# A fused attention, dense MLP and routed-expert kernel: four fixed slots for the expert that leads at 1024 tokens, run while the last group is routed

**Profile.** One profiled execution on the slowest core, in us unless ns is written; L12 is line 12 of the kernel. 1 busy time (PEld: TensorE's weight loads), 2 busy tenths in 40 slices (PEclk: granted clock), 3 DMA queues, 4 the chain that ended last, 5 costly groups with the idle time before them and its releaser, 6 DMA issues.

```text
span 592.2 us, 10442 instructions
## 1 busy us (share of the span) xinstructions
PE 539.6 (91%) x3285; PEld 446.5 (75%) x3286; DVE 258.6 (44%) x559; ACT 258.8 (44%) x561; POOL 97.0 (16%) x193
## 2 busy tenths in 40 slices
PE   3898989999999999999999996069999999999994
PEld 3777878888888888888888885057888887888883
DVE  4675865545432234323124326648122238852211
ACT  1776875556443324334333335046222247752211
POOL 3447690000000000200000200310121111122001
PEclk9998999999999999999999999568999999999998
DMA  8553633333100002100000420399311119810100
GB/s 266 170 157 119 184 93 110 90 90 107 37 0 1 0 2 50 23 0 1 0 1 1 121 94 1 74 322 394 103 53 37 49 46 329 291 36 23 35 18 23
DMA packets 23685, 52.54 MB, mean 89 GB/s; under 512 B 3551, under 2 KB 3759, under 8 KB 23648
## 3 DMA queue, kind: packets, MB, share of 16 engines
q1 hardware_dynamic: 20576, 44.91, 23.8%
q0 software_dynamic: 3072, 7.15, 3.8%
HBM read 44.71 MB, written 7.14 MB: 88 GB/s over the span
## 4 chain that ended last, share of the span: by engine, by line
PE 80%; DVE 5%; ACT 5%; DMA 4%; issue 3%; SPq 1%; POOL 0%; POOLq 0%; DVEq 0%; ACTq 0%
PE bank L575 75%; ACT bank L844 2%; PE bank L766 2%; DMA stage<-in_w_in 1%; DMA estage<-in_w 1%; PE bank L747 1%; DMA qd<-in_q 1%; ACT wexp L837 1%; PE bank L690 1%; PE bank L608 1%; DVE maxr L1032 1%; DVE wexp L1019 1%; DMA xg<-x_rows,gidx 1%; ACT vW L855 1%; DVE probn L1051 0%
## 5 line engine op out<-in xcount | busy, mean ns | idle before, releaser
L575 PE MATMUL bank<-x_hl,win_hi 128*128 128x512 f32 x384 | 118.4, 390 | 0.0
L1204 DVE SCALAR_TENSOR_TENSOR hexp<-hexp,bank 128x512 f32<-128x512 f32 x48 | 33.0, 687 | 142.7 <-ACT hexp L931 142.7
L575 PEld LDWEIGHTS bank<-x_hl,win_hi 128*128 128x128 f32 x384 | 71.9, 188 | 14.9
L929 ACT ACTIVATE hexp<-bank 128x512 f32<-128x512 f32 x48 | 28.7, 597 | 123.4 <-PE bank L575 123.4
L575 PE MATMUL bank<-wexp,xs_hi 128*128 (+1 forms) x240 | 78.8, 410 | 3.3 <-DVE xs_lo L1019 1.4
L575 PE MATMUL bank<-wout_hi,g_hi 128*128 128x512 f32 x192 | 76.1, 396 | 0.7 <-DVE g_lo L1019 0.7
L575 PE MATMUL bank<-wout_hi,g_lo 128*128 128x512 f32 x192 | 74.8, 390 | 0.0
L575 PE MATMUL bank<-wout_lo,g_hi 128*128 128x512 f32 x192 | 74.8, 390 | 0.0
L575 PE MATMUL bank<-x_hl,win_lo 128*128 128x512 f32 x192 | 74.8, 389 | 0.0
L575 PE MATMUL bank<-wexp,hs_hi 128*128 x240 | 58.5, 396 | 1.7 <-ACT hs_hi L837 1.7
L575 PEld LDWEIGHTS bank<-wexp,xs_hi 128*128 128x128 f32 x240 | 46.7, 196 | 15.8 <-issue 3.0
(11 more groups left out here) (153 smaller groups left out, 782.3 us busy)
## 6 DMA issues: line engine op xcount, KB each, us to landing
estage<-in_w SPq DMA_DIRECT2D x40, 512.0 KB, 6.2
vW<-in_v SPq DMA_DIRECT2D x24, 192.0 KB, 4.8
stage<-in_w_in SPq DMA_DIRECT2D x16, 256.0 KB, 2.8
stage<-in_w_out SPq DMA_DIRECT2D x16, 256.0 KB, 2.6
kT<-in_k SPq DMA_DIRECT2D x8, 400.0 KB, 6.1
x_rows<-xrow SPq DMA_DIRECT2D x3, 1026.0 KB
qd<-in_q SPq DMA_DIRECT2D x8, 384.0 KB, 6.8
vW<-vW SPq DMA_DIRECT2D x4, 240.0 KB
```

The costliest lines, as they stand in the source:

```text
L575: return pe.matmul(o, l, r, start=start, stop=stop, skip_group_check=True)
L929: act.activation(hexp[:, F % 2, :], HB[F % 2][:, :], ACT.Relu, scale=-1.0).then_inc(h_neg, 1)
L1204: dve.scalar_tensor_tensor(out=hexp[:, F % 2, :], in0=hexp[:, F % 2, :], scalar=-1.0, in1=HB[F % 2][:, :], op0=ALU.add, op1=ALU.max).then_ ...
```

**Old kernel.**

| | before |
|---|---|
| time, median of three | 593.6 us |
| profiled execution: its time, its span | 594.02 us, 592.2 us |
| TensorE matmul busy | 539.6 us (91%) |
| VectorE busy | 258.6 us (44%) |
| ScalarE busy | 258.8 us (44%) |
| GpSimd busy | 97.0 us (16%) |
| granted TensorE clock, mean | 0.969 |
| DMA moved | 52.54 MB |

**Reference program.**

```python
# attention: q, k, v are (2, 8, 768, 64); k_sum is the maximum and v_sum the mean over blocks of 32
scores = concat(where(|i - j| < 16, q k^T / 8, -1e9), q k_sum^T / 8 + log(32))
x = softmax(scores) @ concat(v, v_sum)          # to (1536, 512)
# dense MLP: w_in (512, 2048), w_out (2048, 512)
h = x @ w_in
x = where(h > 0, h, exp(min(h, 0)) - 1) @ w_out
# experts: w1 (8, 512, 1024), w2 (8, 1024, 512)
logits = x @ w_gate
e_idx = argmax(logits, axis=1)
gate_w = softmax(logits)[arange(N), e_idx]
eom = sigmoid(x @ w_output_gate)
for e in range(8):
    mask = e_idx == e
    out[mask] = gate_w[mask, None] * eom[mask, e, None] * (relu(x[mask] @ w1[e]) @ w2[e])
```

**Patch.** When two groups (1024 tokens) are routed, the expert with the largest count is chosen. Its first four tiles, places 0 to 511 of its list, become slots 0 to 3, whatever is routed later. Where it has fewer than 512 tokens by then, the missing ones are added to its running count, so that later tokens get places behind 511, and the empty places are masked. The list of places is loaded and the four slots' rows are gathered during the last units of the dense MLP. The rows of the last group go to a buffer of their own. TensorE takes the first slot's first layer directly after the last unit, with the last group's transposes and gate products between its chunks, and its ranks after the second slot's first layer. The chosen expert's `w2` is requested when the last unit's first product is done. VectorE works out the table between slots 0 and 1, over nine virtual experts: number 0 is the chosen expert from its fourth tile on, numbers 1 to 8 are the eight experts, with the chosen one's count set to zero. The guess that could be wrong, with its repeated load, is gone. The last unit's second product does its two passes on the high part before it waits for the low part.

```diff
-    SLOTS = N // P - 1 + NE
-    SL = SLOTS + 8
+    EARLY, NV = 4, NE + 1
+    SLOTS = EARLY + 2 * N // (3 * P) + 2 + NE
+    SL = SLOTS + 4
...
+            sp.wait_ge(scattered, (16 * (NG - 1) + DMA_START) * GT)
+            load_places()
             sp.wait_ge(x_ready, (NG - 1) * DC)
             sp.wait_ge(guess_ready, 1)
             e = sp.value_load(table[0:1, TN + 2:TN + 3], min_val=0, max_val=NE - 1)
             for i in W1_CHUNKS:
                 load_chunk(e, i, es_in)
...
-            sp.wait_ge(x_in[0], 16)
+            sp.wait_ge(l1_done, LAST)
             for i in W2_CHUNKS:
                 load_chunk(e, i, es_in)
+            rows_out(NG - 1)
...
+            pool.wait_ge(w_low, len(CHUNKS) - EARLY_IN)
+            pool.wait_ge(x2_out, 16 * (NG - 1) + DMA_START)
+            for u in range(EARLY):
+                if u == 0:
+                    pool.wait_ge(gi_first, 1)
+                else:
                     pool.wait_ge(gi_ready, u)
+                gather_early(u)
+            scatter_places(NG - 1)
...
+            def layer1_first():
+                for c in range(DC):
+                    pe.wait_ge(wsplit_lo, NECH + c + 1)
+                    if c in ROUTE_FIRST:
+                        for step in ROUTE_FIRST[c]:
+                            step(NG, XL)
+                    for hf in range(2):
+                        lo = c * FE + hf * 512
+                        for x, w in ((xs_hi, wexp_hi), (xs_hi, wexp_lo), (xs_lo, wexp_hi)):
+                            ins = mm(EH[hf][:, :], x[:, 0, c * P:(c + 1) * P], w[:, 0, lo:lo + 512],
+                                     c == 0 and x is xs_hi and w is wexp_hi, c == DC - 1 and x is xs_lo)
+                        if c == DC - 1:
+                            ins.then_inc(eh_done, 1)
...
+            ROUTE_FIRST = {2: [turn_row(0)], 3: [turn_row(1), logits(0)]}
+            ROUTE_REST = [turn_row(2), logits(1), turn_row(3), logits(2), logits(3)]
...
+                if F == LAST - 3:
+                    pe.wait_ge(x_in[0], 16)
+                    turn_x(0)
+                if F == LAST - 2:
+                    pe.wait_ge(x_in[1], 16)
+                    pe.wait_ge(xs_ready, 1)
+                    turn_x(1)
+                down(F)
+                if F + 2 < LAST:
+                    up(F + 2)
+
+            layer1_first()
+            for step in ROUTE_REST:
+                step(NG, XL)
             pe.wait_ge(relu_act, 1)
             pe.wait_ge(relu_dve, 1)
             turn_h()
+            for s in range(EARLY):
...
+                pe.wait_ge(xs_ready, s + 2)
+                pe.wait_ge(wsplit_lo, w1_split)
+                layer1(s + 1, half1)
+                if s == 0:
+                    ranks(NG, XL)
...
+            for s in range(EARLY):
+                if s == 0:
+                    pick_expert(NG)
+                if s == 1:
+                    count_tiles()
+                if s >= 2:
+                    now, then = next_experts(s)
+                for hf in range(2):
+                    dve.wait_ge(hs_high, 2 * s + hf + 1)
+                    at = slice(hf * 512, (hf + 1) * 512)
+                    low(hs_lo[:, at], ET[hf][:, :], hs_hi[:, at], hs_ready)
+                if s == 0:
+                    count_picks(NG)
+                    scale_rows(NG)
+                    split_weights(0, 0, W2_CHUNKS[2:3])
+                    find_places(NG)
+                    split_weights(0, 0, W2_CHUNKS[3:4])
+                if s == 1:
+                    make_table()
+                    dve.wait_ge(table_ready, 1)
+                    dve.wait_ge(idx_in, 32)
```

More of the change, by code:

```diff
@@ L175, in build_kernel @@
         idx_all = sb("idx_all", [P, NCOL], I32)
-        early = sb("early", [P, NE], F32)
+        cnt_e = sb("cnt_e", [P, NE], F32)
+        most = sb("most", [P, 1], F32)
+        cand_a = sb("cand_a", [P, NE], F32)
+        best_a = sb("best_a", [P, 1], F32)
+        pick_a = sb("pick_a", [P, NE], F32)
         guess = sb("guess", [P, 2], F32)
+        rem_e = sb("rem_e", [P, EARLY], F32)
+        pad_e = sb("pad_e", [P, EARLY], F32)
+        pad_n = sb("pad_n", [P, 1], F32)
+        pad_a = sb("pad_a", [P, NE], F32)
         next_of = sb("next_of", [P, SL], F32)
@@ L411, in _ @@
                 load_chunk(e, i, es_in)
+            sp.wait_ge(l1_done, LAST)
+            for i in W2_CHUNKS:
+                load_chunk(e, i, es_in)
             rows_out(NG - 1)
             sp.wait_ge(scattered, (16 * NG + DMA_START) * GT)
-            sp.dma_start(idx_all[:, :], idxd.rearrange("(p c) a -> p (c a)", c=NCOL)).then_inc(idx_in, 16)
+            sp.wait_ge(gi_first, 1)
+            sp.wait_ge(gi_ready, EARLY - 1)
+            load_places()
             sp.wait_ge(table_ready, 1)
[L419 to L424, removed]
-            sp.wait_ge(x_in[0], 16)
[L427 to L431, removed]
+            n_used = sp.value_load(table[0:1, TN + 1:TN + 2], min_val=1, max_val=NV)
+            with sp.Fori(1, NV) as j:
                 with sp.If(j < n_used):
@@ L529, in _, with scatter_places @@
             last_place = pool.to_reg(NCOL * P - 1)
[L530 removed]
+            last_token = pool.to_reg(N - 1)
+            def scatter_places(g):
                 pool.wait_ge(zero_in, 16)
[L532 removed]
+                pool.wait_ge(placed, g + 1)
                 for j in range(GT):
@@ L719, in down, with part @@
                     pe.wait_ge(w_low, CHUNK_OF["out", f] - EARLY_IN + 1)
[L720 to L724, removed]
+                passes = ((g_hi, wout_hi), (g_hi, wout_lo), (g_lo, wout_hi))
+                def part(j, some):
+                    for a, w in some:
                         ins = mm(ACC[j][:, :], a[:, F % 2, j * P:(j + 1) * P], w[:, f, :],
                                  f == 0 and a is g_hi and w is wout_hi, f == FC - 1 and a is g_lo)
-                ins.then_inc(l2_done, 1)
[L729 to L743, removed]
+                    return ins
+                if F == LAST - 1:
+                    pe.wait_ge(g_high, F + 1)
+                    for j in range(GT):
+                        part(j, passes[0:2])
+                    pe.wait_ge(g_ready, F + 1)
+                    for j in range(GT):
+                        ins = part(j, passes[2:])
+                else:
+                    pe.wait_ge(g_ready, F + 1)
+                    for j in range(GT):
+                        if f == 0 and g > 0:
+                            pe.wait_ge((row_act, row_dve)[j % 2], 2 * (g - 1) + j // 2 + 1 + START)
+                        ins = part(j, passes)
+                ins.then_inc(l2_done, 1)
             def turn_x(u):
@@ L777, in layer2 @@
                 return ins
[L779 to L789, removed]
+            ROUTE_FIRST = {2: [turn_row(0)], 3: [turn_row(1), logits(0)]}
+            ROUTE_REST = [turn_row(2), logits(1), turn_row(3), logits(2), logits(3)]
+            for F in range(LAST):
+                g, f = divmod(F, FC)
+                if g > 0 and f in ROUTE_PE:
+                    for step in ROUTE_PE[f]:
+                        step(g, XB)
+                if F == LAST - 3:
[11 more added lines that the diff above has]
+                step(NG, XL)
             pe.wait_ge(relu_act, 1)
@@ L792, in _ @@
             turn_h()
-            with pe.Fori(0, SLOTS + 1, RING) as s0:
+            for s in range(EARLY):
+                if s + 1 < EARLY:
+                    half1, w1_split = 0, NECH // 2 + NECH
+                else:
+                    pe.wait_ge(table_ready, 1)
+                    n = pe.value_load(table[0:1, TN:TN + 1], min_val=EARLY + 1, max_val=SLOTS)
+                    both = pe.value_load(table[0:1, s + TJ:s + TJ + 1], min_val=0, max_val=16 * NV)
+                    half1, w1_split, _ = weights_of(both // 16)
+                pe.wait_ge(xs_ready, s + 2)
[3 more added lines that the diff above has]
+                    ranks(NG, XL)
+                pe.wait_ge(x_in[(s + 2) % RING], (s + 2) // RING * 16 + 16)
+                turn_x((s + 2) % RING)
+                pe.wait_ge(y_sb, s + 1)
+                for f in range(FEC):
+                    pe.wait_ge(wsplit_lo, NECH + NECH // 2 + f // 2 + 1)
+                    if f % 4 == 0:
+                        pe.wait_ge(hs_high, 2 * s + (f // 4 + 1))
+                    layer2(s, 0, hs_hi, f)
+                pe.wait_ge(relu_act, s + 2)
+                pe.wait_ge(relu_dve, s + 2)
+                pe.wait_ge(hs_ready, 2 * s + 2)
+                turn_h()
+                for f in range(FEC):
+                    ins = layer2(s, 0, hs_lo, f)
+                ins.then_inc(slot_done, 1)
+            with pe.Fori(EARLY, SLOTS + 1, RING) as s0:
                 for u in range(RING):
@@ L921, in copy_rows, with next_experts, split_next, split_tile @@
                 for j in (0, 2):
-                    act.activation(xrow[:, j, 0:DM], ACC[j][:, :], ACT.Copy).then_inc(row_act, 1)
-            for F in range(NG * FC):
```

(159 more changed lines are left out.)

261 lines of the change are left out of this document (130 added, 131 removed).

**Outcome.** Run time went down by 4.2%.

The changed kernel takes 568.97 us (median of four, 567.93 to 571.29) against 593.76 us (four, 593.09 to 594.54): a ratio of 0.9581, 95% interval 0.9552 to 0.9610, or 24.8 us less. A second comparison, on other executions, gave 569.64 us and 0.9557 (0.9526 to 0.9588).

A forecast was written before the change was run, and what follows sets the result against it. TensorE was taken to bound the kernel nearly everywhere, but to idle where the change acts. 593.6 less 28.6 for the earlier first output plus 1 for the table's chain gave 566.0 us, 8 times in 10 between 559 and 579.

The forecast's parts named there:

- The step from idle stretch to first output: Behind the dense layers: 72 matmuls 16.6 us, routing 5, transposes 2, waits 3; first output near 387 instead of 415.6.
- the 3 us of waits: Before the first output: added for VectorE and ScalarE splitting weights, routing and running slots at once, and for late second-layer weights.
- the starting point: End of the dense layers: the moved work was summed from 359.9 us, right behind the last dense matmul.
- The fourteen slots: Behind the first output: 12.1 us each as before, plus 1 us for the table's chain between VectorE's slot work.
- The number of slots: Must stay 15; a leader with under 512 of 1024 tokens adds one slot of 12.1 us, giving 578 us.

**Why the prediction was right, and what in it was off.**

Forecast were 566.0 us within 559 to 579, and 0.95 for faster. Measured were 568.97 us, 24.8 us less than before where 27.6 were forecast.

**Main cause.** Before the change TensorE waited 24.6 us in all between the end of the dense layers and 420 us, 17.2 us of them for one gather that stood behind routing, table and list. The change puts slots whose tokens are already known into that stretch; the waits there are 1.1 us after it. With everything of the change kept but the slots held back until the last group is routed and the table is done, the kernel took 588.5 us against 569.6: the overlap is worth 18.9 us, some 1.5 of them because the clock did not fall (the first slot's first layer took 7.1 us behind the idle stretch and the second slot's 5.5). The remaining 6.4 us to the 594.9 of the kernel before come from the rest of the change, the lists, gathers and weights that are fetched earlier, and are what is left of them after a loss in the dense layers that is told below. How they divide among the parts was not measured.

**The step from idle stretch to first output held.** It added 16.6 us for 72 matmuls, 5 for routing, 2 for transposes and 3 for waits, 26.6 us, and rounded to 27. Measured were 26.3 us in one profile of the changed kernel, 24.7 in a second one, and 24.7 with its large tiles shifted by 288 bytes. In the second TensorE has no gap: 17.5 us are the large matmuls and 7.2 us the small ones. So the work was sized within 1.1 us, and the 3 us of waits did not come. In their place the first profile has a clock of 0.66 from 375 to 380, behind transposes and products of 16 columns: two first-layer matmuls took 1.20 us instead of 0.62. In the other profile the clock stayed at 1.00, and that is the 1.6 us between the two. That 26.3 lies so near 26.6 is therefore in part luck.

The Trainium skill ("TensorE: Matmul & The Clock Gate", What's actually happening) says that activity releases the throttle and that its ratio has two levels, half and full. The trace agrees: before the change 0.50 stands from 370 to 380, where TensorE does nothing, and 1.00 under the dense layers, with 0.66 as the mean of a window that has both. It also says, of a kernel's start, that the count of slow matmuls varies from run to run. Here the same is seen in the middle: of two profiles of one program, one has the dip and one has not.

**The step that was mis-sized is the starting point.** The prediction began its sum at 359.9, as if the dense layers could not change. Their last matmul starts at 364.3 instead of 359.7: their 1152 matmuls follow each other more slowly (median duration 394 ns for one against 389, in their second layer) and take 281.3 us from the first to the last instead of 276.9. That is 4.4 us given back, and the dense layers also start 0.2 us later. By this alone the first output would come at 391.6 instead of 387; it came at 390.6. The loss showed in every profile of the changed program and in none of the old one, and it did not move when all the large tiles were shifted by 288 bytes in the one and by 224 in the other. In the slots' first layers it was the other way, 396 ns before and 389 after. What in the program does it is not known.

**The fourteen slots cost 1.2 us more; 1 was forecast, and for the reason that was given.** The forecast was that the table's chain between VectorE's slot work costs about 1 us. VectorE ran the chain from 387.2 to 399.0 with one slot's low part in between, then waited 1.1 us for the list of places, and did its half of the third slot's ReLU only at 400.2; TensorE, which needs it, started at 401.0 behind a wait of 0.8 us. That it waited for the ReLU is read from this order. Over all slots behind the first output the waits of TensorE are 3.9 us in the first profile, against 2.8 before the change.

**The end was not in the sum.** From the start of the last output to the end of the span it is 7.7 us instead of 6.6, and 7.8 in a second profile of the changed kernel. No run looks for the cause.

**The number of slots came out right for a wrong reason.** The prediction's sum rested on the first expert in the order of before, which has six tiles or more, being the leader with at least 512 of the first 1024 tokens; with fewer, it said, one more slot comes. By the reference's own choice of experts on these inputs the leader is another one, expert 7, with 425 tokens, and it was filled up with empty places. No slot was added all the same, because 425 tokens need four tiles anyway and none of the last 512 tokens went to it. That the count stayed at 15 is luck with these inputs. Had expert 2 led with its 368 and grown to 880, it would have needed four tiles and four more (880 - 368 = 512 tokens), eight instead of seven: one slot of 12.1 us. That is worked out, not run.

**The late load of the second-layer weights looked like a cause and was not one by itself.** In the chain of waits of before, it holds 7.6 us. With that load alone moved ahead, in the kernel before, the kernel took 595.9 us against 594.9. The second expert's loads then moved up beside the gather, which took 5.1 us instead of 3.6 from issue to use, and VectorE's splits of them came ahead of a ReLU that TensorE waited 1.6 us for. That the loads and splits caused these two delays is read from the order in the trace; no run separates them.

**What to carry to other kernels.**

Where a data-dependent stage must wait for the last of its input, look for a piece that is already decided by the part that has come in, even at the price of some empty places, and run it while the rest is decided; hiding one load inside the same idle stretch gained nothing here, with the next expert's load and splits standing in its place. When work is moved into an idle stretch, sum the engine's own work there at the rate of its rows; here that sum was 23.6 us of work, and 24.7 were measured at a full clock. Where a slot is filled up with empty places, ask what comes later for that expert: the filling costs a slot only if later tokens go there. Compare the untouched stages of both profiles as well: here 4.4 us went in one whose instructions had hardly changed.

**What the runs showed of the hardware.**

Matmuls of the same shape at a granted clock of 1.00 have two spacings in one program, and which stretch has which changes with the program: near 0.227 us with medians of 389 ns, or 0.231 to 0.236 us with medians of 394 to 396 ns. The dense second layers had 389 ns before the change and 394 after it, the slots' first layers 396 before and 389 after. The medians of the dense layers were the same in every profile of one program and unchanged by a shift of the tiles by 224 and 288 bytes.

Where 14.2 us of uninterrupted matmuls were followed by 6.1 us without any, the granted clock was 1.00 during the former and 0.50 for the work behind the latter. And in two executions of one program the same transposes and 16-column products were followed once by a granted clock of 1.00 throughout, and once by 0.66 as the mean from 375 to 380, with matmuls at the lower level in it.
